# A recurrent attention feeding two gated networks: r kept once per head with zeros on the other head's rows, and the state in pairs of chunks

## What was changed

- r is kept as rt, one plane of S columns per head over all 112 rows, the other head's rows of a plane being zero. For levels 1 to 5 one product per chunk, over all 112 rows, gives both heads: 12 products of 64 columns in place of 24 of 32. Level 0 stays one product per head and reads even and odd columns of r from two places, so r's odd half is not copied.
- r is scaled by VectorE for levels 0 to 2 and by ScalarE for 3 to 5, each time over both planes (768 elements a row, before 384), and k the other way round. Each level's product of both heads lies in one bank of PSUM.
- The state: two operations over five pairs of chunks, four steps of one pair each (even), one operation for all odd states.
- k and v by token come in one load. The loads of an item are issued ahead of the store, and r and k wait for other things.
- Only the first three weight matrices are split during attention, one piece of 576 columns per item (before two of 480). The rest (16 pieces of 384 columns) is loaded, split and kept in wr2 during the first batch of the networks, between the gates of the first network.
- The normalisation of the networks is done for three tiles at a time.

```diff
...
+EARLY = 3
+PIECE = OFF[EARLY] // ITEMS
+LATE = 16
+LATE_PIECE = (WCOLS - OFF[EARLY]) // LATE
+assert PIECE * ITEMS == OFF[EARLY] and LATE_PIECE * LATE == WCOLS - OFF[EARLY]
...
+    rt = sb("rt", [PD, 1 + HP, 2, S])
+    kd = sb("kd", [PD, 1 + HP, S])
+    ktv = sb("ktv", [C, 3, 2, PAIRS, 2 * D])
     raw = sb("raw", [128, 2, PIECE])
...
-    wsq = sb("wsq", [PD, LEVELS + 1, HP])
-    y = sb("y", [PD, 2, S])
+    wsq = sb("wsq", [PD, LEVELS + 2, HP])
...
-    v = sb("vt", [C, HP, PAIRS, 2 * D])
...
-    state = sb("state", [PD, 2, STATES, D])
+    even = sb("even", [PD, 2, PAIRS, D])
+    odd = sb("odd", [PD, 2, PAIRS, D])
+    BANK = (0, 3, 2, 2, 0, 3)
...
+    def upper_r(n, level):
+        return half(rt[:, 1 + n % HP, :, :].rearrange("p a t -> p (a t)"), 1 << level, 1)
+    def lower_k(n, level):
+        return half(kd[:, 1 + n % HP, :], 1 << level, 0)
+    def power(n, level):
+        return wsq[:, level, n % HP:n % HP + 1]
+    def alternate(even_ap, odd_ap):
+        return bass.AP(tensor=even_ap.tensor, offset=even_ap.offset,
+                       ap=[list(even_ap.ap[0]), [2, CH // 2], [odd_ap.offset - even_ap.offset + 1, 2]])
...
         def load_rk(n):
             s = n % HP
             if n >= HP:
-                sp.wait_ge(y_done, n - HP + 1)
-                for par in range(2):
-                    sp.dma_start(rk[own(par), s, :, :], rk_d[n, own(par), :, :]).then_inc(rk_in[s], 16)
-            else:
-                for rows in (slice(0, 64), slice(64, PD)):
-                    sp.dma_start(rk[rows, s, :, :], rk_d[n, rows, :, :]).then_inc(rk_in[s], 16)
-        def load_v(n):
-            if n >= HP:
-                sp.wait_ge(y_done, n - HP + 1)
-            sp.dma_start(v[:, n % HP, :, :].rearrange("p j c -> p (j c)"), v_d[n, :, :]).then_inc(v_in[n % HP], 16)
-        def load_kt(n):
+                sp.wait_ge(carried, n - HP + 1)
+                sp.wait_ge(fine_done[LEVELS - 1], n - HP + 1)
+            for par in range(2):
+                rows = own(par) if n >= HP or par else slice(0, ROW[1])
+                sp.dma_start(rt[rows, 1 + s, par, :], rk_d[n, rows, 0, :]).then_inc(rk_in[s], 16)
+                sp.dma_start(kd[rows, 1 + s, :], rk_d[n, rows, 1, :]).then_inc(rk_in[s], 16)
+        def load_ktv(n):
             if n >= 3:
-                sp.wait_ge(update_done, n - 2)
-            sp.dma_start(kt[:, n % 3, :, :].rearrange("p j c -> p (j c)"), kt_d[n, :, :]).then_inc(kt_in[n % 3], 16)
...
         for n in range(ITEMS + 2):
+            if n >= 1 and n + 2 < ITEMS:
+                load_rk(n + 2)
+            if 2 <= n + 1 < ITEMS:
+                load_weights(n + 1)
+            if 3 <= n + 1 < ITEMS:
+                load_ktv(n + 1)
             if n >= 2:
                 store(n - 2)
-            if 2 <= n and n + 2 < ITEMS:
-                load_rk(n + 2)
-            if n + 2 < ITEMS:
-                load_kt(n + 2)
-                load_v(n + 2)
-            if n == 1:
-                load_rk(3)
-            for m in (2 * n + 2, 2 * n + 3):
-                if m < PIECES:
-                    load_raw(m)
...
-        def product(n, level):
+        def place(n, level):
             s = n % 3
-            at = 2 * (level // 3)
             dve.wait_ge(fine_done[level], n + 1)
             if level == 0:
                 if n >= 3:
                 dve.copy_predicated(
...
             else:
                 g = 1 << level
                 cols = PAIRS * HALF
+                dve.wait_ge(placed[level - 1], n + 1)
                 first = CH + (level - 1) * cols
                 dve.copy_predicated(
...
-                    fine_ps[:, at:at + 2, 0:cols].rearrange("p a (n g) -> p a n g", g=g)).then_inc(placed[level], 1)
+                    fine_ps[:, BANK[level], 0:2 * cols].rearrange("p (a n g) -> p a n g", a=2, g=g)).then_inc(placed[level], 1)
+        def clear_others(s):
+            dve.memset(rt[0:64, 1 + s, 1, :], 0.0)
+            dve.memset(rt[64:PD, 1 + s, 0, :], 0.0).then_inc(others_zero, 1)
+        def scale_r(n, level):
+            dve.wait_ge(fine_done[level], n + 1)
+            dve.tensor_scalar(upper_r(n, level), upper_r(n, level), power(n, level), None, ALU.mult).then_inc(
+                r_scaled[level], 1)
         def scale_k(n, level):
...
+            dve.wait_ge(fine_done[level], n + 1)
+            dve.tensor_scalar(lower_k(n, level), lower_k(n, level), power(n, level), None, ALU.mult).then_inc(
+                k_scaled[level], 1)
+        def add_pairs(n):
+            s = n % 2
+            cols = (PAIRS - 1) * D
+            dve.wait_ge(update_done, n + 1)
+            if n >= 2:
+                dve.wait_ge(carried, n - 1)
+            both = even[:, s, 1:, :].rearrange("p j e -> p (j e)")
+            dve.tensor_scalar(both, update_ps[0:PD, 0, 0:cols], power(n, LEVELS), None, ALU.mult).then_inc(first_decayed, 1)
+            dve.wait_ge(first_decayed, n + 1)
+            dve.tensor_tensor(both, both, update_ps[0:PD, 1, 0:cols], ALU.add).then_inc(pair_added, 1)
+        def step_state(n, j):
+            s = n % 2
+            if j == 2:
+                dve.wait_ge(pair_added, n + 1)
             else:
...
+                dve.wait_ge(state_step, n * STEPS + j - 2)
+            dve.scalar_tensor_tensor(out=even[:, s, j, :], in0=even[:, s, j - 1, :], scalar=power(n, LEVELS + 1),
+                                     in1=even[:, s, j, :], op0=ALU.mult, op1=ALU.add).then_inc(state_step, 1)
+        def odd_states(n):
+            s = n % 2
+            dve.wait_ge(state_step, (n + 1) * STEPS)
+            dve.scalar_tensor_tensor(out=odd[:, s, :, :].rearrange("p j e -> p (j e)"),
+                                     in0=even[:, s, :, :].rearrange("p j e -> p (j e)"), scalar=power(n, LEVELS),
+                                     in1=update_ps[0:PD, 0, 0:PAIRS * D], op0=ALU.mult, op1=ALU.add).then_inc(state_ready, 1)
...
         def period(n):
             this, before = n < ITEMS, 1 <= n <= ITEMS
             if this:
-                product(n, 0)
+                scale_r(n, 0)
+                place(n, 0)
             if before:
-                step_state(n - 1, 6, 8)
                 scale_k(n - 1, 3)
-                product(n - 1, 3)
-                step_state(n - 1, 8, STATES)
+                place(n - 1, 3)
+                step_state(n - 1, 4)
+                step_state(n - 1, 5)
+                odd_states(n - 1)
             if this:
-                scale_k(n, 1)
-                product(n, 1)
+                scale_r(n, 1)
+                place(n, 1)
             if before:
                 scale_k(n - 1, 4)
-                product(n - 1, 4)
+                place(n - 1, 4)
             if this:
-                step_state(n, 0, 2)
-                scale_k(n, 2)
-                product(n, 2)
-                step_state(n, 2, 4)
+                scale_r(n, 2)
+                place(n, 2)
+                add_pairs(n)
+                step_state(n, 2)
+                step_state(n, 3)
             if before:
-                product(n - 1, 5)
-            if this:
-                step_state(n, 4, 6)
-            if n + 1 < ITEMS:
-                scale_k(n + 1, 0)
-        scale_k(0, 0)
+                place(n - 1, 5)
+        for s in range(1, HP):
+            clear_others(s)
+        dve.wait_ge(even_zero, 1)
         for n in range(ITEMS + 1):
             period(n)
...
         def scale_ends(n):
-            s, u = n % HP, wu[:, n % HP, 1:2]
-            act.wait_ge(rk_in[s], 32 * (n // HP + 1))
+            s, u = 1 + n % HP, wu[:, n % HP, 1:2]
+            act.wait_ge(rk_in[n % HP], 64 * (n // HP + 1))
             if n:
                 act.wait_ge(fine_done[0], n)
             else:
                 act.wait_ge(wu_in, 16)
-            act.activation(half(ends[:, 0, :], 1, 0), half(rk[:, s, 0, :], 1, 0), ACT.Copy, scale=u)
-            act.activation(half(ends[:, 1, :], 1, 1), half(rk[:, s, 1, :], 1, 1), ACT.Copy,
-                           scale=u).then_inc(ends_scaled, 1)
+            if n < HP:
+                act.wait_ge(others_zero, n + 1)
+            act.activation(half(rt[:, 0, :, :].rearrange("p a t -> p (a t)"), 1, 0), half(rt[:, s, :, :].rearrange("p a t -> p (a t)"), 1, 0),
+                           ACT.Copy, scale=u)
+            act.activation(half(kd[:, 0, :], 1, 1), half(kd[:, s, :], 1, 1), ACT.Copy, scale=u).then_inc(ends_scaled, 1)
         def scale_r(n, level):
-            s = n % HP
-            if level == 0:
-                act.wait_ge(rk_in[s], 32 * (n // HP + 1))
-                act.wait_ge(table, LEVELS + 2)
-                act.wait_ge(ends_copied, n + 1)
-            else:
-                act.wait_ge(fine_done[level], n + 1)
-            upper = half(rk[:, s, 0, :], 1 << level, 1)
-            act.activation(upper, upper, ACT.Copy, scale=wsq[:, level, n % HP:n % HP + 1]).then_inc(r_scaled[level], 1)
+            act.wait_ge(fine_done[level], n + 1)
```

(179 more changed lines are left out.)

192 lines of the change are left out of this document (87 added, 105 removed).

## The computation

```python
B, H, S, D = 4, 8, 768, 48
# attention, for each batch b and head h
state = zeros(D, D)
for t in range(S):
    y[t] = r[t] @ (state + outer(u * k[t], v[t]))
    state = w[:, None] * state + outer(k[t], v[t])
x = y, heads side by side                      # (B, 768, 384)
# first network
h = relu(x @ w_in); u, v = h[..., :512], h[..., 512:]
v_n = (v - mean(v)) / sqrt(var(v) + 1e-6)
x = (u * (w_spatial @ v_n + b_spatial[:, None])) @ w_out
# second network
h = relu(x @ w_in2)                            # (B, 768, 1024)
x = (h * sigmoid(conv3(h, along t))) @ w_out2
```

## The kernel as it stood

| stretch of the span, us | TensorE busy | VectorE | ScalarE | GpSimd | granted TensorE clock | DMA share | GB/s |
|---|---|---|---|---|---|---|---|
| 0 to 17, first loads | 6.01 | 5.57 | 4.88 | 5.55 | 1.00 | 0.90 | 225 |
| 17 to 255, the items | 177.83 | 135.98 | 101.01 | 73.04 | 0.65 | 0.48 | 128 |
| 255 to 262, the turn to the networks | 6.11 | 1.74 | 3.06 | 0.00 | 0.76 | 0.30 | 92 |
| 262 to 736, the networks | 454.38 | 276.83 | 223.69 | 141.09 | 1.00 | 0.05 | 18 |

### Profiler output for the unedited kernel

The page is one execution under the profiler, slowest core; times in us unless marked ns, Lnnn a source line. Parts: engine busy times, 40 slices in busy tenths (PEclk is TensorE's granted clock), DMA queues, the critical chain, the costliest instruction groups (busy, mean ns, idle before and its releaser), DMA issues.

```text
span 736.1 us, 22095 instructions
## 1 busy us (share of the span) xinstructions
PE 644.3 (88%) x9348; PEld 621.6 (84%) x9348; DVE 420.1 (57%) x870; ACT 332.6 (45%) x659; POOL 219.7 (30%) x205
## 2 busy tenths in 40 slices
PE   3678786876678798999998999999999999899997
PEld 3677676876678787999987999997899998799997
DVE  3665565556655365138867226887324977612885
ACT  3344444444443253137574117665214756312765
POOL 3433233322332013113324212442221432312233
PEclk9565866557656699999999999999999999999999
DMA  9544455636551130000030000003000001000001
GB/s 221 159 124 112 135 144 160 175 110 165 134 140 47 36 103 1 1 1 1 1 109 21 0 0 0 0 0 128 0 0 0 0 0 64 0 0 0 0 0 65
DMA packets 19209, 43.38 MB, mean 59 GB/s; under 512 B 2816, under 2 KB 10112, under 8 KB 19136
## 3 DMA queue, kind: packets, MB, share of 16 engines
q1 hardware_dynamic: 19136, 42.30, 20.6%
HBM read 32.85 MB, written 9.44 MB: 57 GB/s over the span
## 4 chain that ended last, share of the span: by engine, by line
issue 45%; POOL 18%; POOLq 0%; PE 0%; ACT 0%
POOL gated L1004 14%; POOL vn L999 4%; PE acc L643 0%; POOLq L1003 0%; POOLq L998 0%; ACT work L747 0%; POOLq L996 0%; POOLq L995 0%; POOLq L994 0%; POOLq L1016 0%
## 5 line engine op out<-in xcount | busy, mean ns | idle before, releaser
L1004 POOL TENSOR_TENSOR gated<-work,gated 128x383 fp32r<-128x383 f32 (+1 forms) x96 | 110.1, 1161 | 257.5 <-ACT gated L747 257.5
L637 PE MATMUL prod<-xT,wr 128*128 128x384 f32 x864 | 158.1, 336 | 11.3 <-ACT hidden L744 11.3
L637 PEld LDWEIGHTS prod<-xT,wr 128*128 128x128 f32 x864 | 150.3, 188 | 14.2 <-ACT hidden L744 13.8
L416 PE MATMUL fine_ps<-rk 48*64 48x32 f32 x3840 | 104.7, 257 | 39.9 <-issue 32.5
L416 PEld LDWEIGHTS fine_ps<-rk 48*64 48x64 f32 x3840 | 96.6, 179 | 44.0 <-issue 37.2
L643 PE MATMUL acc<-wr,gated 128*128 128x384 f32 x576 | 105.6, 336 | 3.5 <-POOL gated L1004 3.5
L643 PEld LDWEIGHTS acc<-wr,gated 128*128 128x128 f32 x576 | 100.0, 188 | 5.7 <-POOL gated L1004 5.7
L637 PE MATMUL prod<-wr,vn 128*128 128x384 f32 x576 | 103.0, 335 | 1.8 <-ACT hidden L744 1.8
L637 PEld LDWEIGHTS prod<-wr,vn 128*128 128x128 f32 x576 | 99.9, 188 | 3.1 <-ACT hidden L744 3.1
L747 ACT ACTIVATE gated<-work 128x383 fp32r<-128x383 f32 (+1 forms) x96 | 50.0, 521 | 112.7 <-DVE work L948 112.1
L345 ACT ACTIVATE rk<-rk,wsq 112x384 f32<-112x384 f32 x96 | 58.5, 623 | 81.5 <-PE fine_ps L416 80.5
(11 more groups left out here) (75 smaller groups left out, 741.5 us busy)
## 6 DMA issues: line engine op xcount, KB each, us to landing
rk<-in_rk SPq DMA_DIRECT2D x28, 288.0 KB, 5.1
raw<-in_wpack SPq DMA_DIRECT2D x32, 240.0 KB, 6.2
kt<-in_kt SPq DMA_DIRECT2D x16, 288.0 KB, 6.3
vt<-in_v SPq DMA_DIRECT2D x16, 288.0 KB, 6.6
attention_out<-y SPq DMA_DIRECT2D x32, 144.0 KB, 2.3
x_in<-attention_out SPq DMA_DIRECT2D x4, 1152.0 KB, 5.9
out_dram<-work SPq DMA_DIRECT2D x16, 192.0 KB, 1.9
rk<-in_rk SPq DMA_DIRECT2D x4, 384.0 KB, 7.0
```

Of the source, the lines that this page charges most:

```text
L416: last = pe.matmul(out[:, j * HALF:(j + 1) * HALF].rearrange("p (n g) -> p n g", g=g), rk[own(par), s, 1, cols], right, start=True, stop=True)
L637: last = pe.matmul(out, left(a, k), right(c, k), start=(k == 0 and n == 0), stop=(k == kk - 1 and n == 2))
L1004: pool.tensor_tensor(gated[:, g % 2, 1, lo:hi], work[:, g % 2, lo:hi], gated[:, g % 2, 0, lo:hi].bitcast(fp32), ALU.subtract).then_inc(g_l ...
```

## Forecast, written ahead of the run

TensorE was taken to bound both attention and networks (454 of 474 us). From 737.5 us, 35 came off for stalls (30) and clock (5), and 2 were added for the networks: 704 us, range 680 to 727.

## Measured

Change in run time: -9.0%.

The changed kernel took 672.47 us (median of 4 runs, 668.0 to 676.05), the kernel before 737.24 us beside it (4 runs). The ratio is 0.9104, with a 95% interval of 0.9062 to 0.9145: 65 us faster, outside the range of the prediction. The profiled execution took 668.0 us.

What follows compares the result with a forecast made beforehand.

Steps and rivals of the forecast that it cites:

- TensorE sets the pace of the items: Attention: TensorE is the limiting engine, busy for 178 of 238 us, with most of the rest issue stalls, 46 us.
- 120 of those cost what 240 cost: Levels 1 to 5 in attention: 120 new 64-column matmuls take as long as 240 small ones, so their own time hardly falls.
- The stalls called issue: Attention: with 28% fewer instructions, stalls fall from 2.9 us an item to about 1, 30 us over 16 items.
- the period: Attention: the new time per item, 12 to 12.5 us, with VectorE near 9 us and ScalarE at 8, both under it.
- stay high somewhat longer: Attention: TensorE's clock stays high for longer as the stalls fall, worth 5 us more.
- instructions that arrive by DMA and get behind the loads: Attention: the issue stalls, 46 us in some 30 stalls, are taken for instructions arriving late behind the loads.
- the smaller loads: Attention: loads fall by some 10%, named beside the 28% fewer instructions, with no separate time given.
- the prediction's 14.4: Attention: time of one item before the change, 14.4 us, of which levels 1 to 5 are 6.5.
- the second term: Networks: about 4 us lost to the late weights and about 2 us given back by the normalisation by threes.
- the late weights: Networks, first batch: 16 copies and subtractions between the gates, with two buffers only, should cost about 4 us.
- the normalisation: Networks: normalising by threes gives back about 2 us.

## Afterwards

### Why the time fell by more than was predicted

**The cause.** One product per chunk for both heads, over all rows and into one bank of PSUM per level, gives 48 of the 65 us. With the products put back per head, each in a bank of its own, and everything else left as changed, the kernel took 0.9757 of the time before in place of 0.9104, and the 16 items of the attention took 236 us in the profile in place of 183 (239 before). Another 13 us are a wait of TensorE for ScalarE in the networks, which the normalisation of three tiles at a time removed: with the old normalisation the wait of 13.1 us came back, the networks took 476 us in place of 461, and the ratio was 0.9322.

**What was right.** TensorE sets the pace of the items; its own time per product was forecast as "120 of those cost what 240 cost", and the trace has 0.92 us for the 24 new matmuls of a level, 0.90 us for the 48 old ones, both at the high clock. The stalls called issue (TensorE idle with nothing in the profile to wait for) fell by 23 us, from 48.0 to 25.0, where the prediction had 30. VectorE and ScalarE stayed under the period: 152 and 117 us busy of 183.

**The step that failed: the clock.** The prediction took the low clock as a result of the stalls, fewer of which would let it "stay high somewhat longer", and gave that 5 us of the sum. The mean granted clock over the items, as a share of full speed, went from 0.65 to 0.90, and TensorE's busy time fell by 27 us, from 178.8 to 151.5, for the same results; with the array time of the products nearly unchanged at the high clock, that is what the clock gave. So the term was 5 and came to 27. The rest of the 56 us of the items are 23 of stalls and 7 of waits for VectorE (11.8 to 4.7 us), which the prediction did not name.

Stalls stand before most falls of the clock, but they do not decide how long it stays low. In the changed kernel each of the six falls came behind one of the six longest stalls, and the clock was back after 3 to 7 us. In the kernel before ten of the 14 falls came with a stall of 1 us or more, and the clock was back after 6.5 to 24 us. With products per head over all rows it fell behind stalls of 3.5 and 1.3 us and stayed low for 89 and 130 us, with TensorE busy nearly throughout. The same seen over whole kernels:

| kernel, over its items | product of levels 1 to 5 | us | TensorE busy | issue | clock | falls of the clock | matmuls per us |
|---|---|---|---|---|---|---|---|
| before | 48 rows, 32 columns | 239 | 178.8 | 48.0 | 0.65 | 14 | 28 |
| before, loads nearly empty | 48 rows, 32 columns | 213 | 176.1 | 23.2 | 0.67 | 16 | 32 |
| changed, products per head | 48 rows, 32 columns | 236 | 181.7 | 40.9 | 0.67 | 15 | 29 |
| changed, per head over all rows | 112 rows, 32 columns | 292 | 281.4 | 9.3 | 0.62 | 3 | 23 |
| changed, merged over one head's rows | 48 rows, 64 columns | 200 | 189.7 | 7.4 | 0.71 (too high, see below) | 3 on record | 24 |
| changed | 112 rows, 64 columns | 183 | 151.5 | 25.0 | 0.90 | 6 | 26 |
| changed, loads nearly empty | 112 rows, 64 columns | 166 | 144.6 | 12.5 | 0.94 | 2 | 29 |

"Loads nearly empty" means that the loads of r, k, v and weights during the items, all but the first ones, were cut to a row or two; the items then work on old data. The merged product over one head's rows leaves out the second head's part. Halving the stalls moved the clock by 0.02 in one kernel and by 0.04 in the other. Two kernels with 7.4 and 9.3 us of stalls, in which TensorE was busy for 95 and 96% of the items, were granted 0.71 and 0.62. By the duration of equal products the first of them was slower than its record says: the 48 matmuls of the outputs, 0.89 us at the high clock and 1.53 at the low one, ran at the low rate in 15 of its 16 items, which makes its clock some 0.56, an estimate. Only the product that has both the rows of two heads and 64 columns was granted 0.90. The kind of product is not all either: the kernel with 112 rows and 32 columns had 0.52 for 220 us and then, with no stall before the rise, 1.00 for 35 us.

The Trainium skill, "TensorE: Matmul & The Clock Gate", section "What's actually happening", says that the gate is set by how busy the engine has been recently. The falls behind stalls agree with that. The returns don't, by busy time as the profile counts it: in those two kernels the clock stayed low under a busy TensorE. What else decides the return, these runs don't settle. Its section "Seeing it yourself" warns that clock events in a trace can be unreliable, which the durations here bear out in one run.

**How the 53 us of the items divide.** Against the kernel with the products per head, TensorE is busy for 30 us less, stalls for 16 us less, and waits for VectorE for 9 us less (together 55, as a wait that began before the stretch is counted whole); the last of these goes with the banks of PSUM, one per level where the products per head had two. Fewer instructions and the clock pull against each other: with the merged product over one head's rows the clock stayed low, issue was 7.4 us and the items took 200 us. With all rows TensorE is faster, meets its stalls again (25.0 us), and takes 183 us. So by the profiles some 36 us belong to fewer instructions and fewer banks without a better clock, and 17 us net to the clock that the full rows bring. By the ratios the second part is 8 us of 48; two profiles of the same items differ by 5 us, so the split is rough, though both ways give it the same sign.

**The stalls.** With the loads as they are they rise with the rate at which TensorE takes instructions: 7 to 9 us at 23 or 24 matmuls per us, 25 at 26, 48 and 41 at 28 and 29. With nearly empty loads they are half as long at higher rates. That fits instructions that arrive by DMA and get behind the loads, as the prediction had it, but no run watched an instruction's own transfer, and the half that stays with empty loads has no shown cause. The Trainium skill, "Runtime: NRT & Kernel Launch", section "Instruction fetch mechanics", says that instructions come in blocks of 16 KiB through a queue of their own, and that the cost of going from one block to the next is mostly hidden. The block agrees: the instruction queue moved 0.97 MB in 59 packets before, 16.4 KB each (44 packets after). Whether it was hidden no run shows: if the 48 us of stalls are late instructions, it was not.

**The loads and the state.** The prediction gave the smaller loads a part in the gain. With the products put back, the items were 3 us shorter than before, no more than two profiles of the same items can differ, and that is all that the loads, their order and the new state show together. An item took 14.9 us before (239 over 16); the prediction's 14.4 was a little short, which its sum does not use. The state in pairs saved VectorE nothing. Before, an item took 10 steps of 260 ns and a copy of 199 ns, 2.8 us. Now it takes 4 steps, two operations of 459 and 404 ns and one of 515 ns. Half of the 64 steps take no more than 269 ns, which would make 2.5 us an item, but eight of the 32 pairs of steps took 1.4 to 2.9 us in place of 0.57, each while GpSimd was at an operation over 128x576, so that the mean is 418 ns and an item comes to 3.0 us.

**The networks.** This is the second term that was mis-sized. The prediction had the networks 2 us longer: 4 for the late weights, 2 back from the normalisation. The late weights cost nothing that TensorE shows (107.73 us busy of the first batch's 108 us), and the normalisation gave 13. The size of the second term stood in the trace before, as TensorE's only large wait of the networks, 13.1 us in 12 waits for ScalarE's hidden, which stands behind the normalisation in ScalarE's order. The prediction did not connect the two.

### What to carry to other kernels

When TensorE's clock is low in a stage of many small products, ask two things of the trace: what the engine did before each fall, and how long the clock took to come back. Mostly stalls answered the first here, and halving them moved the mean by 0.02 to 0.04. The kind of product changed the second: the same work in fewer, wider products brought the clock from 0.65 to 0.90, though each product costs twice as much at a given clock. Zeros on rows that would lie idle paid here only because they let two products become one; the same zeros with the products left apart made the kernel 3.6% slower than it had been. And give every wait of the critical engine that the profile names a line in the sum, and ask of each part of the change whether it moves that wait.

### What was not expected of the hardware

- A stretch with TensorE busy for 218.7 of 220 us was granted a mean clock of 0.52, and the next 35 us, with the same products and no stall between, 1.00. No run shows what made it rise.
- The recorded clock can be wrong for some 60 us: it said 1.00 where equal groups of matmuls took 1.44 us for 44, as at 0.50.
- At the low clock a matmul over 112 rows took 58 ns with 32 columns and 65 ns with 64 (weights of 64 columns in both): half the columns saved next to nothing.
- A step of the state, 112x48, takes VectorE 0.27 us with both inputs in SBUF as with one of them in PSUM, but only the first kind had outliers, up to 1.48 us (the second never over 0.27 us). Two steps in a row took 2.85 us where GpSimd ran two operations over 128x576, each 1.4 us, in the same time:

```profile
179.53 2.85 DVE L260 SCALAR_TENSOR_TENSOR even<-even,wsq 112x48 f32<-112x48 f32 x2
179.54 1.41 POOL L340 TENSOR_TENSOR ktv<-ktv,wtok 128x576 f32<-128x576 f32 x1 [5.53 <-DMA ktv<-in_ktv]
180.91 1.40 POOL L345 TENSOR_TENSOR wr<-raw,wr 128x576 fp32r<-128x576 f32 x1
```
